# One block for attention and experts: the first slot's work moves ahead of the old boundary

### What is the reference?

```python
attn = _attn_ref(q, k, v, tau)          # (4, 8, 576, 64): softmax over the scores within tau of the row's maximum
x = attn.transpose(0, 2, 1, 3).reshape(B * S, H * D)        # 2304 rows of 512
# experts: each row goes to the one expert with the best logit
logits = xn @ en.T / tau                # rows and embeddings normalized
expert_idx = np.argmax(logits, axis=1)
gate_w = probs[np.arange(N), expert_idx]                    # softmax weight of that expert
for e in range(8):
    mask = expert_idx == e
    h = np.maximum(x[mask] @ w1[e], 0.0)                    # 512 -> 1024
    out[mask] = gate_w[mask, None] * (h @ w2[e])            # 1024 -> 512
# last layer
h = out @ w_in                                              # 512 -> 2048
y = (np.maximum(h, 0.0) + np.log1p(np.exp(-np.abs(h)))) @ w_out
```

### What was edited?

The functions `attention` and `experts` become one, `attention_experts`, with one block; each engine's expert stream follows directly on its attention stream. The experts' tiles take addresses and PSUM banks of attention's. SyncE waits for all zeros and all scatters and then loads slot 0; the zero writes read a full tile of zeros (2 KB per row, where two halves of 1 KB were read before), which VectorE clears in a free attention tile. ScalarE's squares of the last batch and the gates' square root and exponential now stand behind the attention stream, with no barrier ahead of them. TensorE runs 48 dummy products there instead of 26 before and 9 behind the boundary. GpSimd issues the cast of expert 1's first weights before it waits for the scatters to land. SyncE issues slot 2's load ahead of the small gate transfers.

```diff
-def attention(...):
+def attention_experts(...):
...
-    past, pastw = (t[0:1, 0:SLOTS * E].rearrange("o (s e) -> o s e", e=E) for t in (q_in[0], k_in[0]))
+    past, pastw = (p4[1][0:1, i * SLOTS * E:(i + 1) * SLOTS * E].rearrange("o (s e) -> o s e", e=E) for i in range(2))
+    blank = p4[0][:, 0:DM]
...
+    h_ps = [bank(sc_ps[0], i) for i in range(2)]
+    ht_ps = [bank(sc_ps[1], i) for i in range(2)]
+    tr, y_ps = (bank(sc_ps[2], i) for i in range(2))
...
         @block.sync
             sp.wait_ge(s_tail, 1)
+            sp.wait_ge(s_blank, 1)
             for e in range(E):
                 at = sp.value_load(tail_row[0:1, e:e + 1], min_val=0, max_val=E * CAP - P)
-                sp.dma_start(xs_dram[bass.ds(at, P), :].rearrange("p (h d) -> p h d", h=2),
-                             zeros[:, :].unsqueeze(1).to_broadcast([P, 2, DM // 2])).then_inc(s_zero, 16)
+                sp.dma_start(xs_dram[bass.ds(at, P), :], blank).then_inc(s_zero, 16)
             sp.wait_ge(s_zero, 16 * (E + 1))
+            sp.wait_ge(s_qlo, HEADS)
+            sp.wait_ge(s_scat, 16 * B * CH)
+            sp.dma_start(xs[0][:, :], xs_dram[0:P, :]).then_inc(s_xs[0], 16)
+            sp.wait_ge(rt.s_tab, 1)
+            sp.dma_start(xs[1][:, :], xs_dram[bass.ds(row_of(1), P), :]).then_inc(s_xs[1], 16)
+            load(0, 0)
+            sp.wait_ge(s_g, 1)
...
         @block.tensor
             rank(B - 1)
             pe.wait_ge(rt.s_w[0], 1)
-            warm_up(nc, sc_ps[0][:, 0:BANK], unit(0), 26)
+            warm_up(nc, bank(sc_ps[0], 0), unit(0), 48)
+            x_T(0, 0)
+            up(0, 0)
+            pe.wait_ge(rt.s_tab, 1)
+            x_T(1, 1)
+            h_T(0)
...
         @block.scalar
             stages(step)
+            for c in range(CH):
+                sum_squares(nc, act, rt, XF, XR, square, B - 1, c)
+            gate_parts()
+            x_hi(0)
+            relu(0)
...
         @block.vector
             stages(step)
+            dve.wait_ge(s_t, CH * (HEADS - 1))
+            nc.vector.memset(blank, 0.0).then_inc(s_blank, 1)
             choose_a(B - 1)
             choose_b(B - 1)
             places(B - 1, CHUNKS)
             nc.vector.tensor_copy(tail_row[:, :], rt.base[B % 2][0:1, :]).then_inc(s_tail, 1)
             tables()
+            gates()
+            x_lo(0)
...
         @block.gpsimd
             stages(step)
+            pool.wait_ge(s_scat, 16 * CH * (B - 1))
             scatter(B - 1, range(CH))
...
-            pool.wait_ge(rt.s_scat, 16 * B * CH)
-            pool.wait_ge(rt.s_sq, B * CH)
-            load_raw(1, raw2, w2_v[1])
...
             pool.wait_ge(rt.s_tab, 1)
-            expert(1, ((raw1, w1_v[2]), (raw2, w2_v[2])))
+            pool.wait_ge(s_pv, HEADS)
+            cast(0, 1, 1)
+            pool.wait_ge(rt.s_scat, 16 * B * CH)
+            pool.wait_ge(rt.s_sq, B * CH)
+            load_raw(1, raw2, w2_v[1])
+            split(0, 1, 1)
+            load_raw(0, raw1, w1_v[2])
+            cast(1, 1, 1)
+            split(1, 1, 1)
+            load_raw(1, raw2, w2_v[2])
...
-        @block.tensor
-            warm_up(nc, wu_ps[:, :], ring[:, 0, 0, :], 9)
-            x_T(0, 0)
-            up(0, 0)
```

More of the change, by code:

```diff
@@ L88, in __init__ @@
         self.ends = ar("ends", [1, 8], I32)
+        self.early = ar("early", [1, 2], I32)
         self.s_x = sem("s_x")
@@ L96, in __init__, with sum_squares, attention_experts @@
         self.s_raw = [sem(f"s_raw{i}") for i in range(2)]
-def attention(nc, sem, pb, areas, ident, XF, XR, raw, ring, first, rt, emb_sb, qT, kT, v, tau, emb, moe_tau, w1, w2, xs_dram):
+def sum_squares(nc, act, rt, XF, XR, square, b, c):
+    n = CH * b + c
+    act.wait_ge(rt.s_x, 2 * H * (b + 1))
+    if n:
+        act.wait_ge(rt.s_sq, n)
+    rows = P if c < FULL else REM
+    src = XF[:, b % 2, c, :] if c < FULL else XR[0:REM, b % 2, :]
+    nc.scalar.activation(square[0:rows, :], src, ACT.Square,
+                         accum_out=rt.ss[0:rows, b, c:c + 1]).then_inc(rt.s_sq, 1)
+def attention_experts(nc, sem, pb, areas, ident, XF, XR, raw, ring, first, rt, gate, dest, emb_sb, qT, kT, v, tau, emb,
+                      moe_tau, w1, w2, w_in, w_out, xs_dram, ys_dram):
     ar, ar2 = areas
+    sl = Arena(nc, ar.at)
     OW = D + E
@@ L119, in attention @@
     square = ar("square", [P, DM], F32)
+    ie_at = ar.at
     IE = ar("IE", [P, H, 2, OW], F32)
+    lp_at = ar.at
     LP = [ar(f"LP{i}", [P, CH, H, E], F32) for i in range(2)]
@@ L169, in attention, with bank @@
     rank_ps = t_ps[:, BANK - (CH + 1) * E:BANK]
+    xs = [sl(f"xs{i}", [P, DM], F32) for i in range(2)]
+    xth = sl("xth", [P, KD, P], F32R)
+    xtl = sl("xtl", [P, KD, P], F32R)
+    hr = sl("hr", [P, F1], F32)
+    hth = sl("hth", [P, KF1, P], F32R)
+    htl = sl("htl", [P, KF1, P], F32R)
+    ys = [sl(f"ys{i}", [P, DM], F32) for i in range(2)]
+    sl.at = ie_at
+    nrm = sl("nrm", [P, B, CH], F32)
+    rn = sl("rn", [P, B, CH], F32)
+    lgn = sl("lgn", [P, B, CH, E], F32)
+    lgm = sl("lgm", [P, B, CH], F32)
+    exs = sl("exs", [P, B, CH, E], F32)
+    esum = sl("esum", [P, B, CH], F32)
+    rowf = sl("rowf", [P, B, CH], F32)
+    rowi = sl("rowi", [P, B, CH], I32)
+    back = sl("back", [P, B, CH], F32)
+    past2 = sl("past2", [P, B, CH, E], F32)
+    g20 = sl("g20", [P, B, CH], F32)
+    grem = sl("grem", [P, 2, 2], F32)
+    drem = sl("drem", [P, 2, 2], I32)
+    assert sl.at <= lp_at, (sl.at, lp_at)
+    def bank(t, i):
+        return t[:, i * BANK:(i + 1) * BANK]
+    h_ps = [bank(sc_ps[0], i) for i in range(2)]
+    ht_ps = [bank(sc_ps[1], i) for i in range(2)]
+    tr, y_ps = (bank(sc_ps[2], i) for i in range(2))
     def halves(t):
@@ L228, in attention @@
     s_x, s_sq, s_lr, s_scat = rt.s_x, rt.s_sq, rt.s_lr, rt.s_scat
+    s_early = sem("s_early")
+    s_blank = sem("s_blank")
+    s_tick = sem("s_tick")
+    s_nrm = sem("s_nrm")
+    s_lgs = sem("s_lgs")
+    s_exp = sem("s_exp")
+    s_g = sem("s_gate")
+    s_gd = sem("s_gd")
+    s_xs = [sem(f"s_xs{i}") for i in range(2)]
+    s_tx = sem("s_tx")
+    s_xh = sem("s_xh")
+    s_xt = sem("s_xt")
+    s_h = sem("s_h")
+    s_ra = sem("s_ra")
+    s_rd2 = sem("s_rd2")
+    s_hT = sem("s_hT")
+    s_hh = sem("s_hh")
+    s_ht = sem("s_ht")
+    s_y = sem("s_y")
+    s_yc = sem("s_yc")
+    s_yst = [sem(f"s_yst{i}") for i in range(2)]
+    s_raw, s_cast, s_w = rt.s_raw, rt.s_cast, rt.s_w
+    w1_v = w1.rearrange("e (kc p) f -> e p kc f", p=P)
+    w2_v = w2.rearrange("e (kc p) d -> e p kc d", p=P)
+    wout_v = w_out.rearrange("(g kc p) d -> g p kc d", g=2, p=P)
+    win_v = w_in.rearrange("(g kc p) f -> g p kc f", g=2, p=P)
+    raw1 = raw[0][:, :].rearrange("p (kc f) -> p kc f", f=F1)
+    raw2 = raw[1][:, :].rearrange("p (kc d) -> p kc d", d=DM)
+    rawo = [x[:, :].rearrange("p (kc d) -> p kc d", d=DM) for x in raw]
+    rawi = [x[:, :].rearrange("p (kc f) -> p kc f", f=F2) for x in raw]
     q_h = qT.rearrange("b h d s -> (b h) d s")
@@ L306, in _, with row_of, load, store @@
             stages(step)
+            def row_of(s):
+                return sp.value_load(rt.slot_row[0:1, bass.ds(s, 1)], min_val=0, max_val=E * CAP + (E - 2) * P)
+            def load(s, p):
+                sp.wait_ge(s_tx, s + 1)
+                sp.dma_start(xs[p][:, :], xs_dram[bass.ds(row_of(s + 2), P), :]).then_inc(s_xs[p], 16)
+            def store(s, p):
+                sp.wait_ge(s_yc, s + 1)
+                sp.dma_start(ys_dram[bass.ds(s * P, P), :], ys[p][:, :]).then_inc(s_yst[p], 16)
             sp.wait_ge(s_tail, 1)
+            sp.wait_ge(s_blank, 1)
             for e in range(E):
                 at = sp.value_load(tail_row[0:1, e:e + 1], min_val=0, max_val=E * CAP - P)
-                sp.dma_start(xs_dram[bass.ds(at, P), :].rearrange("p (h d) -> p h d", h=2),
-                             zeros[:, :].unsqueeze(1).to_broadcast([P, 2, DM // 2])).then_inc(s_zero, 16)
+                sp.dma_start(xs_dram[bass.ds(at, P), :], blank).then_inc(s_zero, 16)
             sp.wait_ge(s_zero, 16 * (E + 1))
+            sp.wait_ge(s_qlo, HEADS)
[5 more added lines that the diff above has]
+            sp.wait_ge(s_g, 1)
+            for half_, at in ((0, 0), (1, REM)):
+                sp.dma_start(gate[at:at + REM, TT - 2:TT], grem[0:REM, half_, :]).then_inc(s_gd, 16)
+                sp.dma_start(dest[at:at + REM, TT - 2:TT], drem[0:REM, half_, :]).then_inc(s_gd, 16)
+            load(1, 1)
+            store(0, 0)
+            with sp.Fori(2, SLOTS - 4, 2) as s:
+                for u in range(2):
+                    load(s + u, u)
+                    store(s + u - 1, 1 - u)
+            load(SLOTS - 3, 0)
+            for s in range(SLOTS - 4, SLOTS):
+                store(s, s % 2)
+            sp.wait_ge(s_gd, 64)
+            sp.wait_ge(s_yst[0], 16 * (SLOTS - SLOTS // 2))
+            sp.wait_ge(s_yst[1], 16 * (SLOTS // 2))
         @block.tensor
@@ L438, in step, with expert_of, x_T, up @@
                     emb_T()
```

(273 more changed lines are left out.)

68 lines of the change are left out of this document (removed).

### Where does the old version spend its time?

The page is one execution under the profiler, slowest core; times in us unless marked ns, Lnnn a source line. Parts: engine busy times, 40 slices in busy tenths (PEclk is TensorE's granted clock), DMA queues, the critical chain, the costliest instruction groups (busy, mean ns, idle before and its releaser), DMA issues. The chain is left out here.

```text
span 1119.8 us, 18294 instructions
## 1 busy us (share of the span) xinstructions
PE 1060.4 (95%) x5811; PEld 849.2 (76%) x5812; DVE 597.4 (53%) x1226; ACT 557.7 (50%) x1029; POOL 522.5 (47%) x496
## 2 busy tenths in 40 slices
PE   4999999999985999999999996999999999999997
PEld 3777777777754788888888884788788788788886
DVE  5888888888852221212121214756565555656564
ACT  5888888897862222222122215545445444445453
POOL 7666787876622617644764471232223123122222
PEclk9999999999997999999999998999999999999999
DMA  3577242353205767777677762000100100010010
GB/s 108 160 230 231 64 123 81 106 160 81 67 15 186 285 195 236 286 280 256 225 293 294 244 219 100 1 29 10 38 20 20 37 9 26 2 38 20 1 38 20
DMA packets 59939, 135.36 MB, mean 121 GB/s; under 512 B 24280, under 2 KB 28120, under 8 KB 57056
## 3 DMA queue, kind: packets, MB, share of 16 engines
q0 software_dynamic: 14496, 84.94, 21.9%
q1 hardware_dynamic: 45376, 49.58, 14.8%
HBM read 76.83 MB, written 19.92 MB: 86 GB/s over the span
## 5 line engine op out<-in xcount | busy, mean ns | idle before, releaser
L1389 POOL TENSOR_TENSOR gl<-rc,gh 128x512 fp32r<-128x512 f32 (+1 forms) x80 | 92.9, 1182 | 300.6 <-ACT gh L1517 300.6
L1009 POOL TENSOR_TENSOR ring<-raw,ring 128x1024 f32 (+1 forms) x64 | 151.1, 2391 | 46.7 <-DMA ring<-raw 46.6
L579 DVE TENSOR_REDUCE nmx<-sc_ps 128x1 f32<-128x576 f32 x160 | 120.4, 753 | 41.0 <-PE sc_ps L332 40.6
L455 ACT ACTIVATE ering<-sc_ps,nmx 128x576 f32<-128x576 f32 x160 | 118.1, 738 | 15.3 <-DVE nmx L579 13.8
L1567 DVE TENSOR_SCALAR rc<-c_h 128x512 f32<-128x512 f32 (+1 forms) x80 | 51.0, 638 | 137.4 <-ACT ea L1504 135.8
L1420 PE MATMUL c_h<-c_xT,ring 128*128 128x512 f32 (+2 forms) x320 | 120.8, 378 | 3.1 <-DVE c_xT L1541 3.1
L331 PE MATMUL sc_ps<-khl,qhh 128*128 128x288 f32 x320 | 106.0, 346 | 15.9 <-POOL khl L795 12.2
L1421 PE MATMUL c_h<-c_xT,ring 128*128 128x512 f32 (+2 forms) x320 | 120.8, 378 | 0.0
L1504 ACT ACTIVATE ea<-c_h 128x512 f32<-128x512 f32 (+1 forms) x80 | 44.5, 556 | 151.0 <-PE c_h L1422 151.0
L1422 PE MATMUL c_h<-c_xT,ring 128*128 128x512 f32 (+2 forms) x320 | 119.6, 374 | 0.0
L1435 PE MATMUL c_o<-ring,gh 128*128 128x512 f32 x288 | 115.4, 401 | 1.3 <-POOL gl L1389 1.3
(11 more groups left out here) (206 smaller groups left out, 2290.8 us busy)
## 6 DMA issues: line engine op xcount, KB each, us to landing
ring<-raw POOLq DMA_DIRECT2D x16, 2048.0 KB, 10.3
raw<-in_moe_w_dram POOLq DMA_DIRECT2D x14, 2048.0 KB, 9.7
q_in<-in_q_dram SPq DMA_DIRECT2D x64, 144.0 KB, 2.8
k_in<-in_k_dram SPq DMA_DIRECT2D x64, 144.0 KB, 2.9
xs<-rows_in SPq DMA_DIRECT2D x25, 256.0 KB, 3.6
slots_out<-ys SPq DMA_DIRECT2D x25, 256.0 KB, 4.3
v<-in_v_dram SPq DMA_DIRECT2D x32, 128.0 KB, 2.7
first<-in_moe_w_dram SPq DMA_DIRECT2D x2, 2048.0 KB, 11.5
```

The lines of the kernel that those rows point to most:

```text
L455: nc.scalar.activation(flat(ering[g % 2]), halves(sc_ps[g % NS]), ACT.Exp, bias=nmx[:, g % 4, 0:1]).then_inc(s_e, 1)
L579: nc.vector.reduce_max(nmx[:, at, 0:1], halves(sc_ps[g % NS]), AX_XY, negate=True).then_inc(s_max, 1)
L1009: ins = nc.gpsimd.tensor_tensor(ring[:, bass.ds(side, 1), 2 * u + 1, w].rearrange("p o w -> p (o w)"), raw[u][:, w], ring[:, bass.ds(side, ...
L1389: nc.gpsimd.tensor_tensor(gl[:, fc % 4, 0:n], rc[fc % 2][:, 0:n], gh[:, fc % 4, 0:n].bitcast(F32), ALU.subtract).then_inc(s_gl, 1)
```

### What were the times without the change?

| | |
|---|---|
| time, median of 3 runs | 1121.58 us (1121.36 to 1124.04) |
| profiled execution, its own time | 1121.44 us |
| its span in the trace | 1119.8 us |
| TensorE busy over the span | 1060.4 us (95%) |
| TensorE busy from 440 to 460 us (experts) | 20.00 us |
| TensorE busy from 346 to 352 us (around the boundary) | 0.00 us |
| the 26 dummy products before the boundary | 336.48 to 344.25 us, 7.77 us |
| granted TensorE clock, 362 to 366 us | 0.50 |

### What was predicted before the run?

TensorE bounds the kernel from the second slot on, waiting before that for slot 0's rows. Zeros near 357 and rows near 361 put the first product at 364.3, 2.2 us later: 1123.8 us, 8 in 10 between 1116.5 and 1128.0.

### Did it help?

Run time stayed within half a per cent, up by 0.18%.

The changed kernel took 1124.76 us (median of 20 runs, 1122.27 to 1126.85), the kernel before 1122.80 us in its 20 runs beside them. The ratio is 1.0018 with an interval from 1.0011 to 1.0026: 2.0 us slower, between 1.2 and 2.9.

A forecast was written before the change was run, and what follows sets the result against it.

The forecast's parts named there:

- the early bulk moves cost more than the merge wins: Before slot 0: expert 1's early cast and load share engines with zeros and slot 0's load; first product 2.2 us later.
- The prize of the merge without contention: At the old block boundary: slot 0's load issued at 351, first expert product near 357, 5 us won, 1116.5 us.
- the landing of the zeros: Ahead of slot 0's load: with half the zeros sharing engines with both bulk moves, they land near 357.
- The price of the row load: Slot 0's load beside the bulk moves: rows land near 361, after zeros near 357; undisturbed landing 2.9 us.
- the forecast's rule: At the first expert product: later products follow without gaps, so the change is worth what it moves 362.15.
- The dummy products: On TensorE before slot 0: they end near 350, too early to hold the clock; first products run at 0.50.
- The strongest rival: Slot 0's load meets both moves, takes 12.4 us; product near 368, 1127.5 us; no own chance, slower overall 0.35.

### Why was the prediction right in its direction and its total, and where its terms were off?

The main cause of the measured outcome: the cast and the load of expert 1's weights, 2 MB each, are issued right behind the last scatters and share the DMA engines with the zero writes that the first slot waits for. The last zero write takes 11.1 us to land instead of 2.4. With nothing but these two moves put behind slot 0's rows, the merged kernel takes 1115.73 us instead of 1124.76. The forecast was a kernel 2.2 us slower than the one before (1123.8 on 1121.58); measured was 2.0 us slower (1124.76 beside 1122.80). The direction and the mechanism were right; that the total came so close is in part luck, as the terms show.

- **The forecast that the early bulk moves cost more than the merge wins** was right. From the last ranking to the first expert product the kernel before needs 26.2 us, the merged kernel 30.9 us, and the merged kernel with both moves later 19.2 us: the merge wins 7.0 us, and the moves take 11.7 us. With only the load put behind slot 0's rows it was 25.7 us, so the cast costs 6.5 and the load 5.2 of it. The converse holds: the old kernel with the cast alone moved ahead took 1127.80 us beside 1122.25.
- **The prize of the merge without contention** was put at 5 us and measured 7.0 us at the first expert product. The forecast let slot 0's load come 1.8 us earlier and be followed by the product after about 6 us instead of 9.35, since the gates no longer stand ahead of the copy. With the bulk moves put later the load came 2.2 us earlier, and the product followed it after 4.6 us: the landing took 2.5 us and not 2.9, the transposes, copy and subtraction 2.1 us and not 3. The forecast put the gain behind the load down to the gates alone. In part it seems to be that of nine dummy products: before, TensorE ran them ahead of slot 0's transposes, which began 4.0 us after the load's issue; without them it was 2.5 us. This is read from the traces and was not tried by itself. One reading was off as well: the copy at 360.26 was put down to ScalarE's table load, but that ended at 359.69, and the gates' exponential ahead of the copy then waited for VectorE until 360.02.
- **The term that was mis-sized is the landing of the zeros.** The forecast had it 21.1 us after the last ranking (357 in the old trace); it was 25.5 us (last issue at 353.9, 11.1 us to land, ranking at 339.45). A single row load beside two bulk moves, 12.4 us in the old trace, was the right neighbour; it should have been used for the last zero write, not only for the load behind it.
- **The price of the row load was in the wrong place.** The forecast gave slot 0's load about 4 us beside the moves. It took 2.7 us, as an undisturbed one: by then the zeros in front of it had waited until the cast had landed, and the DMA share was down to 0.51.
- **These errors together:** the forecast put the first expert product 2.2 us later; it came 4.7 us later. By the forecast's rule, that the change is worth what it moves this product, the kernel should have been 4.7 us slower. The total still fitted because of two things that the forecast did not have, and that is luck. First, the low clock was shorter: the first products ran at half clock for 3.1 us (370.36 to about 373.5) and not for 5.3 us (362.15 to 367.43), so that slot 1 began 3.6 us later and not 4.7. Secondly, the unused tile of 32 bytes moves the weights' buffer; put into the old kernel alone it gave a ratio of 0.9989, 1.2 us less (0.1 to 2.4). 3.6 less 1.2 is 2.4, inside the 1.2 to 2.9 us measured; this is an estimate from single traces and one ratio near the noise.
- **The dummy products** were said to end too early to hold the clock. They did: they ended at 354.29 with the full clock, and slot 0's first transposes began 13.5 us later at 0.50. With both bulk moves later the wait was only 3.8 us; the transposes still ran at 0.95, but the first products at 0.50. Whether 48 dummies instead of 26 and 9 cost or gain time was not tried.
- **The strongest rival**, slot 0's load itself taking 12.4 us and a kernel of 1127.5 us, did not come: that wait fell on the zeros.

### What carries over to other kernels?

A transfer that only has to be there later is not free while the one that everything waits for is still on its way: here two prefetches of 2 MB, whose data TensorE never waited for in either place, delayed 256 KB of zeros by nearly 9 us and turned a gain of 6.5 us (1115.73 beside 1122.25) into a loss of 2. When a barrier is removed, look at what it kept from starting, and let prefetches wait for the landing of the critical load with one semaphore. Before such a change, read the time to landing of a small transfer with and without bulk moves beside it, and charge the slow value to the first critical transfer that overlaps them. What follows it may find the engines free again, as slot 0's load did here (2.7 us).

### What was not expected of the hardware?

An unused tile that moves the weights' buffer by 32 bytes shortened a turn of the last layer's loop from 92.46 to 91.82 us, with the same instructions; all four kernels with that tile show 91.7 to 91.8 us, both without it 92.5 us. Why is open.

The same four kernels show VectorE's 8 by 64 operation on the embeddings at 2.23 us, the two without the tile at 0.26 and 0.29 us, though none of the tiles it reads or writes moves. GpSimd writes its constants in that time. The Trainium skill, "GPSIMD Engine Reference", section "Key points", says that GpSimd shares its SBUF interfaces with VectorE and contends with VectorE's instructions in a 2-port mode or with two SBUF inputs. The long times could be that, but GpSimd writes constants beside the short ones too, no run here separated the two engines or shows which kind this operation is, and why 32 bytes should decide it is not shown.
